# Low-activation edge passes with 64 instead of 128 weight columns

## What was changed

The low activation is multiplied only with the 64 high edge columns and is added to rows 0 to 63 of `acc_edge`; the product of low activation and low weight is no longer formed in these passes. In the lower half the third and fourth edge passes change places, so that a 128-column pass is the last into the accumulator. The tail (`whole_edge`) is untouched.

```diff
@@ top_second
                 elif i in (1, 3):
                     pe.wait_ge(g_lo_ready, CHUNKS * n + k + 1)
-                    done = nc.tensor.matmul(edge[:], w[:, P:2 * P], lo, start=False, stop=False)
+                    done = nc.tensor.matmul(edge[0:EDGE, :], w[:, P:D], lo, start=False, stop=False)
                     if i == 3:
                         done.then_inc(edge_top_added, 1)
@@ bottom_second
-                if i in (0, 2):
+                if i in (0, 3):
                     if i == 0:
                         pe.wait_ge(edge_top_added, PAIRS * n + c // 2 + 1)
-                    nc.tensor.matmul(edge[:], w[:, P:2 * P], hi, start=False, stop=False)
-                elif i in (1, 3):
-                    done = nc.tensor.matmul(edge[:], w[:, P:2 * P], lo, start=False, stop=last and i == 3)
+                    done = nc.tensor.matmul(edge[:], w[:, P:2 * P], hi, start=False, stop=last and i == 3)
                     if i == 3:
                         done.then_inc(acc_edge_ready if last else edge_bottom_added, 1)
+                elif i in (1, 2):
+                    nc.tensor.matmul(edge[0:EDGE, :], w[:, P:D], lo, start=False, stop=False)
```

## The computation

```python
w = np.exp(w - max); w = w / (sum + 1e-09)
out = np.einsum('hk,bskhg->bshg', w, x_unf)      # 7 causal taps, 8 heads
h = x @ w_in;  g = np.maximum(0.01 * h, h)        # layer 0, 192 -> 2048
x = g @ w_out                                     # 2048 -> 192
h = x @ w_in2                                     # layer 1
g = np.where(h >= 1, h, np.where(h <= -1, 0.0, (h + 1) ** 2 / 4))
return g @ w_out2
```

## Baseline

| | |
|---|---|
| time, median of 3 (lowest, highest) | 1123.61 us (1122.91, 1124.44) |
| span of the profiled execution | 1122.2 us |
| PE busy, matmuls | 1117.6 us (100%), 9758 |
| PEld busy, weight loads | 1102.8 us (98%) |
| DVE busy | 897.8 us (80%) |
| ACT busy | 799.1 us (71%) |
| granted TensorE clock in the steady part | 1.00 |
| low-activation edge passes, upper half (L564) | 508 |
| low-activation edge passes, lower half (L592) | 508 |

### Its profile

How to read it: one execution, slowest core, us unless ns; L and a number is a source line. 1 busy time by engine, 2 the same in 40 slices (tenths; PEclk the granted TensorE clock), 3 DMA queues, 4 the chain that set the end, 5 groups by cost and what they waited for, 6 DMA issues and landing times.

```text
span 1122.2 us, 25759 instructions
## 1 busy us (share of the span) xinstructions
PE 1117.6 (100%) x9758; PEld 1102.8 (98%) x9758; DVE 897.8 (80%) x1512; ACT 799.1 (71%) x1476; POOL 53.8 (5%) x86
## 2 busy tenths in 40 slices
PE   9999999999999999999999999999999999999998
PEld 8889999999999999999999999999999999999998
DVE  7888877788778887788878888887788877888665
ACT  6878677586775857768577675866758677686786
POOL 7451000000000000000000000000000000000000
PEclk9999999999999999999999999999999999999999
DMA  6330100101001010010100101010010100100001
GB/s 143 103 76 2 27 4 2 30 2 29 2 1 30 1 30 1 3 28 1 29 1 11 21 1 30 1 15 16 1 30 1 26 6 1 30 1 15 1 1 29
DMA packets 112872, 21.95 MB, mean 20 GB/s; under 512 B 104048, under 2 KB 112752, under 8 KB 112752
## 3 DMA queue, kind: packets, MB, share of 16 engines
q1 hardware_dynamic: 110192, 19.81, 9.6%
q10 hardware_dynamic: 2560, 0.52, 0.2%
HBM read 14.02 MB, written 6.29 MB: 18 GB/s over the span
## 4 chain that ended last, share of the span: by engine, by line
PE 100%; DVE 0%; ACT 0%; issue 0%
PE hidden L506 11%; PE hidden L500 7%; PE hidden L504 7%; PE hidden L502 7%; PE acc_main L570 7%; PE acc_main L574 7%; PE acc_main L572 7%; PE acc_edge L564 7%; PE acc_edge L561 7%; PE acc_main L602 3%; PE acc_main L600 3%; PE acc_main L598 3%; PE hidden L520 3%; PE hidden L522 3%; PE hidden L518 3%; PE hidden L527 3%
## 5 line engine op out<-in xcount | busy, mean ns | idle before, releaser
L786 ACT CAST g_hi<-g 128x512 fp32r<-128x512 f32 x510 | 299.5, 618 | 267.2 <-PE acc_main L602 198.5
L1090 DVE TENSOR_TENSOR g_lo<-g,g_hi 128x512 fp32r<-128x512 f32 x510 | 335.1, 690 | 93.9 <-ACT g_hi L786 89.1
L1084 DVE SCALAR_TENSOR_TENSOR g<-hidden,pre 128x512 f32<-128x512 f32 x256 | 176.7, 690 | 101.5 <-ACT pre L774 96.1
L506 PE MATMUL hidden<-op_edge,w_edge 64*128 64x512 f32 x768 | 255.8, 386 | 0.0
L518 PE MATMUL hidden<-op_hi,w_main 64*128 64x512 f32 x512 | 197.9, 387 | 0.0
L500 PE MATMUL hidden<-op_hi,w_main 64*128 64x512 f32 x512 | 197.9, 386 | 0.0
L522 PE MATMUL hidden<-op_hi,w_main 64*128 64x512 f32 x512 | 197.9, 386 | 0.0
L527 PE MATMUL hidden<-op_edge,w_edge 64*128 64x512 f32 x512 | 197.7, 386 | 0.0
L520 PE MATMUL hidden<-op_lo,w_main 64*128 64x512 f32 x512 | 197.7, 386 | 0.0
L502 PE MATMUL hidden<-op_lo,w_main 64*128 64x512 f32 x512 | 197.7, 386 | 0.0
L504 PE MATMUL hidden<-op_hi,w_main 64*128 64x512 f32 x512 | 197.7, 386 | 0.0
(11 more groups left out here) (143 smaller groups left out, 2784.8 us busy)
## 6 DMA issues: line engine op xcount, KB each, us to landing
x_in<-in_x_dram SPq DMA_DIRECT2D x65, 64.0 KB, 2.2
out_dram<-y_main SPq DMA_DIRECT2D x60, 64.0 KB, 1.8
stage<-in_moe_w_out_dram SPq DMA_DIRECT2D x16, 192.0 KB, 2.9
x_in_edge<-in_x_dram SPq DMA_DIRECT2D x66, 32.0 KB, 1.9
stage<-in_moe_w_in_dram SPq DMA_DIRECT2D x32, 64.0 KB, 2.4
out_dram<-y_edge SPq DMA_DIRECT2D x32, 64.0 KB, 1.8
stage<-in_moe_w_in_dram SPq DMA_DIRECT2D x15, 128.0 KB, 2.4
x_in<-in_x_dram ACTq DMA_DIRECT2D x3, 64.0 KB, 3.3
```

The lines of the kernel that those rows point to most:

```text
L506: done = nc.tensor.matmul(h[:], w_edge[l][top, i - 3, cols], op_edge[l][b][top, :], start=False, stop=False)
L786: nc.scalar.copy(hi_of(n, c)[:], g[c % SLOTS][:]).then_inc(g_hi_ready, 1)
L1090: nc.vector.tensor_tensor(lo_of(n, c)[:], g[c % SLOTS][:], hi_of(n, c)[:].bitcast(F32), ALU.subtract).then_inc(g_lo_ready, 1)
```

## On the chip

Run time went up by 0.76%.

The kernel took 1131.53 us, the median of three runs (1131.41 to 1133.16), against 1123.61 us before: a ratio of 1.0076, with a 95% interval of 1.0056 to 1.0096, which is 7.9 us more. The profiled execution spans 1129.8 us (before 1122.2), again at a granted clock of 1.00.

What follows compares the result with a forecast made beforehand. The prediction took TensorE to bound the whole kernel, with DVE and ScalarE off the path. No streaming saved, nothing for the swap, and 508 x 13.4 ns = +6.8 us of visible weight load gave 1130.4 us, predicted as 1130, range 1119 to 1160.

Steps and rivals of the forecast that it cites:

- TensorE sets the time: Whole kernel: the chain of waits lies on TensorE; about 0.227 us per lane and pass, 512 columns still streamed, no streaming saved.
- The lanes run side by side: Upper and lower lanes, 508 low-activation edge passes each: a change of x per pass was worth 508 times x.
- x is 13.4 ns: Each low-activation edge pass: a 64-column weight load loses the wide form and shows twice as long, 508 x 13.4 ns = +6.8 us.
- The swap of the two lower passes: Lower half's edge passes: changing places was worth nothing, both being in the same lane with data long ready.
- The other side: Low-activation edge passes: the visible load halves with its columns, 508 x 6.7 ns = -3.4 us, 1120.2 us; faster 0.22.
- The rival of a stop at each change of shape: Passes of another shape do not overlap with the other lane: 1,016 passes, +420 us, about 1540 us; chance about 0.25.
- the one change of shape: The step from 64 to 128 rows, 0.32 us from start to start, used to price stops at shape changes.
- The chances: Odds given for the changed kernel's time: faster 0.22, same 0.28, slower 0.50.

## Review

### Why the prediction came near, and which of its steps failed

Two words first. TensorE's passes run in two lanes, one for the upper and one for the lower 64 rows of the array. A narrow pass is one whose weights fill fewer than 128 columns.

The main cause of the measured +7.9 us (1131.5 us against 1123.6): narrow passes delay their lane, two in a round of 19 passes. They cost about 20 ns a round when a 128-column pass stands between them and about 31 ns when they are neighbours (33 ns in the undisturbed rounds of the traces), and the lower half's two are neighbours because of the swap. The lower half alone, changed, took 1131.9 us against 1123.5; the swap alone, with 128 columns, took 1123.64 against 1123.59.

- **TensorE sets the time, in two lanes with 227 ns from start to start, and no streaming is saved.** Right. Each pass streams 512 columns of activation however many array columns its weights fill: with weights of 32 columns the kernel took 1131.6 us, not less than with 64. In 500 us of the steady part 4380 passes start, 4416 before.
- **The lanes run side by side, so a change of x per pass is worth 508 times x, and not 1,016 times.** Right. With narrow passes in the upper half alone the kernel took 1128.7 us, in both halves, standing apart in each, 1128.8. What one lane pays, the other hides; 508 x 10 ns = 5.1 us.
- **x is 13.4 ns: a pass takes 226.7 ns, 512 columns at 2.4 GHz are 213.3 of them, the rest was taken for the visible part of the weight load, and a 64-column load was to show for twice the time.** The term, 6.8 us, came near; its size and its reason did not hold. Measured are 10 ns a pass apart and 15.5 ns adjacent (31 ns / 2), and 13.4 ns lies between them by luck. If a narrow load went column by column, 64 columns costing 13.4 ns more than the full load, then 32 columns would have cost nothing and 96 columns twice 13.4 ns; 32 took 1131.6 us, 96 apart 1128.5, the same as 64 apart. The recorded load is shorter with fewer columns (104 ns for 32, 131 for 64, 184 for 128), and the price doesn't follow it. The Trainium skill, "TensorE: Matmul & The Clock Gate", the section on weight-path perf modes, has the fast weight load on when the weights are 128 and their type is not FP32. The price for every width tried below 128, down from 120 columns (1127.1 us), fits the first condition. Two things speak against the link: the rows give the type of these loads as f32 (the kernel declares float32r), and the recorded loads grow by 0.83 ns a column up to 128, with no sign of a faster load there. A narrow pass also writes fewer rows of the accumulator, and no run separates that from its load. So what inside the pass costs the time is open.
- **The swap of the two lower passes is worth nothing.** This is the step that failed. With 128-column passes it is so (1123.64 us). With narrow ones the swap makes neighbours of them, and that is worth 2.7 us of the 7.9: with the lower half in the order low, high, low, high, which keeps them apart, the kernel took 1128.8 us. The old order, high, low, high, low, was not run with narrow passes below; in the upper half alone it cost 5.1 us. Without the swap's price the forecast of +6.8 us would have stood against a measured +5.2.
- **The other side, a visible load that halves (1120.2 us).** It didn't come. None of the widths of 32, 64, 96 and 120 columns was faster than 128.
- **The rival of a stop at each change of shape (1540 us).** It didn't come: in the changed kernel the longest mean step next to a narrow pass is 236 ns where 227 is normal, and the two lanes still overlap. Its price was read from "the one change of shape", which isn't the only one (128-row passes also run in the first 12 us), and that row's 0.32 us stand behind steps of 0.23 us in a lane that runs alone, so that the change itself shows 0.1 us there. The Trainium skill, "TensorEngine Tiling (Array Packing)", Tiling Modes, has TensorE drained when the tiling mode changes. Between 64-row 128-column and 64-row 64-column passes the traces show nothing of the size of a drain; whether the mode changes between them no row shows. Passes of 96 and 120 columns have a price of the same kind, so it isn't one of the 64-column shape.
- **The chances.** They didn't follow the forecast's own sum. It gave 1130 us, 0.6% more, while half of the chance stood on a slower kernel and 0.28 on the same time; and the stop of 1540 us, with a chance of 0.25, lay far outside the range of 1119 to 1160 us.

What stays open: why neighbours cost more than passes apart, why 96 columns cost more than 64 as neighbours (1135.6 us against 1131.5) and the same apart, and why 120 is a little cheaper. They may be one question: an undisturbed round of a lane lasts a whole number of 6.67 ns in the traces, 646 before, 648 with 120 columns apart, 649 with 64 or 96 apart, 651 with 64 and 653 with 96 adjacent.

### What to carry to other kernels

In this kernel, where each pass streams 512 columns and TensorE is busy all the time, filling fewer columns of the array saved no time: 128 columns, with products that nobody needs, took 1123.6 us, and 120, 96, 64 and 32 took 3.6 to 12 us more. Where narrow weights can't be avoided, keep them from standing next to one another in their lane (with 64 columns 1128.8 us apart, 1131.8 adjacent). Since the lanes hide one another's price and the dearer one sets the pace, it should help to give each lane the same number; unequal numbers in both lanes were not run. When TensorE is 100% busy before and after, count the matmuls that start in a fixed stretch: the busy time hides such a change, the count shows it (4416 against 4380 in 500 us).

### What the runs showed of the hardware

- The delay is not taken at the narrow pass alone. With two 64-column passes apart, the mean steps from the one into the first narrow pass on are 226, 236, 228, 233 and 231 ns where 227 is normal, so the loss trails into steps between 128-column passes. With 120 columns it is a clean 233 ns into each narrow pass.
- A lane without any narrow pass shows the same steps when the other has them. With narrow passes in the upper half alone, the lower lane's steps from its second low-activation edge pass on are 226, 236, 228, 233, 231, half a round behind the upper lane's. So a slip in a lane of 128-column passes doesn't point to its own instructions.
- The recorded time of a weight load follows its columns (104, 131, 158, 178 and 184 ns for 32, 64, 96, 120 and 128) and said nothing of the price: 0, 3.6, 5.0 and 5.2 us for 128, 120, 96 and 64 columns standing apart; with neighbours in the lower half 7.9 us for 64, 8.0 us for 32 and 12.0 us for 96.
- At a granted clock of 1.00 the mean undisturbed round of 19 passes lasted a whole number of 6.67 ns (646 before, 648 to 653 with narrow passes), though single steps in it, such as 236 ns, did not.
